# Three reorderings in a fused attention, MLP and mixture-of-experts kernel: rank products behind a down chunk, a table read during the pad row, block 0 in steps of one, one, two

## The diff under test

Block 0's hidden chunks are grouped (0), (1), (2,3), (4,5), ... instead of (0,1), (2), (3), (4,5), ...; there are nine steps either way. With one chunk in step 0, the third score product of that step goes to its place in the other steps. On TensorE the rank products of the last block come after the first down chunk of expert 0's first tile. SyncE reads expert 0's tile count and first slot before it waits for the pad row, not after. On GpSimd the first y store comes before the pad rows of experts 1 to 7.

```diff
 def hidden_steps(first):
     if first:
-        return [(0, 1), (2,), (3,)] + [(j, j + 1) for j in range(4, NJ, 2)]
+        return [(0,), (1,)] + [(j, j + 1) for j in range(2, NJ, 2)]
     return [(j, j + 1) for j in range(0, NJ, 2)]
...
             sp.wait_ge(table_ready, 1)
             pad(sp, 0, pad_first)
+            n, first = expert_table(sp, 0)
             sp.wait_ge(pad_first, 16)
             sp.wait_ge(row_out, 16 * QB * NB)
...
-            n, first = expert_table(sp, 0)
             with sp.Fori(0, n) as i:
...
             pool.wait_ge(table_ready, 1)
+            store_y(0)
             for e in range(1, E):
                 pad(pool, e, pad_out)
-            store_y(0)
             pool.wait_ge(row_out, 16 * QB * NB)
             load_weights(2)
...
-                    late = lead == 0 and i == 0
+                    late = lead == 0 and i == 0 and len(js) > 1
...
                     expert_up(1, range(2, KC))
+                    expert_down(range(0, 1))
                     ranks(last, count=True)
+                    expert_down(range(1, 2))
                 else:
                     expert_up(1, range(1, KC))
-                expert_down(range(0, 2))
+                    expert_down(range(0, 2))
                 transpose_hidden(1)
```

## What the kernel has to compute

```python
# 4 x 8 heads, 768 positions, head size 64; 4 sink keys and a window of 128
scores = q @ k.T / sqrt(64);  keep = (pos_k < 4) | ((rel >= 0) & (rel < 128))
x = softmax(where(keep, scores, -1e9)) @ v          # to [3072, 512]
h = maximum(x @ w_in, 0);  x = (h * h) @ w_out      # 512 -> 2048 -> 512
logits = x @ w_gate                                 # 8 experts
e_idx = argmax(logits, axis=1)
gate = softmax(logits)[e_idx]
eom = 1 / (1 + exp(-(x @ w_output_gate)))
for e in range(8):                                  # top-1 expert, 512 -> 1024 -> 512
    ye = maximum(x[e_idx == e] @ w1[e], 0) @ w2[e]
    out[e_idx == e] = gate * eom[:, e] * ye
```

## Baseline

| what | us |
|---|---|
| time, median of 3 runs (lowest, highest) | 1100.84 (1100.43, 1104.41) |
| the profiled execution's own time | 1100.15 |
| its span | 1098.7 |
| TensorE busy | 1077.3 (98%) |
| VectorE, ScalarE, GpSimd busy | 688.2, 546.3, 284.4 |
| TensorE waits for `kl` (low part of the keys), 2 times, longest at 69.04 | 2.8, longest 2.21 |
| TensorE waits for `xg`, once, at 760.67 | 1.46 |
| TensorE's granted clock in 68-70, 70-72, 72-74, 74-76 | 1.00, 0.59, 0.56, 1.00 |
| load of expert 1's first rows into `xg`: issue, time to landing | 765.84, 6.7 |
| y values of the first tile written (`yrow`): start, duration | 752.14, 0.74 |
| store of the first y tile on GpSimd: start, duration | 761.91, 1.02 |
| first weight load of expert 2 on GpSimd | 762.93 |

### Its profile

One profiled execution on the slowest core, in us unless ns is written; L12 is line 12 of the kernel. 1 busy time (PEld: TensorE's weight loads), 2 busy tenths in 40 slices (PEclk: granted clock), 3 DMA queues, 4 the chain that ended last, 5 costly groups with the idle time before them and its releaser, 6 DMA issues.

```text
span 1098.7 us, 18093 instructions
## 1 busy us (share of the span) xinstructions
PE 1077.3 (98%) x5820; PEld 934.6 (85%) x5821; DVE 688.2 (63%) x1608; ACT 546.3 (50%) x1304; POOL 284.4 (26%) x448
## 2 busy tenths in 40 slices
PE   7989999999999999999999999999999999999998
PEld 5879899999989889989989989987788887788886
DVE  5788877876877876787786763655646222834222
ACT  5667664655564665465556443443645222733222
POOL 4623232423332332242333230104122000310010
PEclk9999999999999999999999999999999999999999
DMA  8434212221312131222131104325765111821110
GB/s 207 127 127 156 71 49 67 83 66 45 92 56 65 55 95 45 75 73 66 45 104 44 50 30 172 113 70 204 259 229 191 47 39 41 287 85 39 48 36 32
DMA packets 43914, 103.94 MB, mean 95 GB/s; under 512 B 10303, under 2 KB 17343, under 8 KB 43841
## 3 DMA queue, kind: packets, MB, share of 16 engines
q1 hardware_dynamic: 29184, 52.38, 16.3%
q0 software_dynamic: 11632, 39.62, 9.9%
q10 hardware_dynamic: 3024, 11.01, 3.2%
HBM read 87.75 MB, written 16.29 MB: 95 GB/s over the span
## 4 chain that ended last, share of the span: by engine, by line
PE 91%; DVE 5%; ACT 1%; DMA 1%; issue 1%; SPq 0%; POOL 0%; DVEq 0%; ACTq 0%; POOLq 0%
PE triple L791 23%; PE triple L805 23%; PE triple L1006 14%; PE triple L983 13%; PE double L715 3%; PE triple L762 3%; PE double L993 2%; PE triple L750 2%; PE double L820 2%; PE triple L727 1%; PE triple L961 1%; PE triple L993 1%; PE double L813 1%; DVE wset L1327 1%; PE double L741 1%
## 5 line engine op out<-in xcount | busy, mean ns | idle before, releaser
L791 PE MATMUL triple<-xthi,wset 128*128 128x384 f32 x1024 | 289.5, 342 | 0.7 <-DVE xtlo L1415 0.5
L805 PE MATMUL triple<-wset,h2hi 128*128 128x512 f32 x768 | 249.0, 406 | 0.0
L791 PEld LDWEIGHTS triple<-xthi,wset 128*128 128x128 f32 x1024 | 188.2, 188 | 6.0 <-DVE xtlo L1415 3.3
L1006 PE MATMUL triple<-wset,eht 128*128 128x512 f32 x672 | 175.0, 402 | 0.0
L791 PE MATMUL triple<-xtlo,wset 128*128 128x384 f32 x512 | 173.2, 338 | 0.0
L983 PE MATMUL triple<-wset,ext 128*128 128x512 f32 x672 | 166.6, 397 | 0.0
L805 PEld LDWEIGHTS triple<-wset,h2hi 128*128 128x128 f32 x768 | 137.7, 190 | 22.9
L1134 ACT ACTIVATE r<-triple 128x384 f32<-128x384 f32 x128 | 62.3, 486 | 183.9 <-PE triple L791 183.7
L805 PE MATMUL triple<-wset,h2lo 128*128 128x512 f32 x384 | 152.2, 396 | 0.0
L983 PEld LDWEIGHTS triple<-wset,ext 128*128 128x128 f32 x672 | 124.1, 188 | 25.6
L1006 PEld LDWEIGHTS triple<-wset,eht 128*128 128x128 f32 x672 | 122.0, 189 | 25.3 <-issue 0.5
(11 more groups left out here) (194 smaller groups left out, 1628.6 us busy)
## 6 DMA issues: line engine op xcount, KB each, us to landing
raw_qk<-qk SPq DMA_DIRECT2D x55, 454.0 KB, 3.3
stage<-w_exp POOLq DMA_DIRECT2D x48, 512.0 KB, 5.6
xg<-expert_rows SPq DMA_DIRECT2D x29, 257.0 KB, 2.7
raw_v<-v SPq DMA_DIRECT2D x55, 128.0 KB, 2.3
mlp_stage<-w_mlp ACTq DMA_DIRECT2D x13, 512.0 KB, 4.0
stage<-w_exp SPq DMA_DIRECT2D x8, 512.0 KB, 6.6
stage<-w_exp ACTq DMA_DIRECT2D x8, 512.0 KB, 3.7
raw_vs<-vs SPq DMA_DIRECT2D x8, 256.0 KB, 3.0
```

What stands on the lines that cost most here:

```text
L791: mm = pe.matmul(up[j % 2][:, 0:BT], w_in[:, a, j // 2, c, P * (j % 2):P * (j % 2) + P], xt[par][b][:, c, :], start=c == 0 and (a, b) == P ...
L805: mm = pe.matmul(acc[q][:, :], h2[a][:, j % 2, P * q:P * q + P], w_out[:, b, j, :], start=j == 0 and (a, b) == PASSES[0], stop=j == NJ - 1 ...
L1006: mm = pe.matmul(yps[:, :], eht[a][:, P * c:P * c + P], w2[par][:, b, c, :], start=c == 0 and (a, b) == PASSES[0], stop=c == FC - 1 and (a ...
```

## On the chip

About level: a run takes 0.22% more time than it did.

The kernel became slower, by little: 1104.13 us median against 1101.54 of the kernel before on the same chips (22 runs each), ratio 1.0022 with a 95% interval of 1.0014 to 1.0031. Against the kernel before that is +2.6 us, where the forecast was -1.2. The profiled execution took 1102.96 us, its span 1101.5, 2.8 us more than before.

The account below looks back on a forecast made before the run. The prediction took TensorE to bound the kernel, 1077.3 of 1098.7 us busy. It summed 1100.8 - 1.0 (block 0) - 0.2 (tail) = 1099.6 us, range 1097.6 to 1101.8.

Parts of the forecast that it names:

- Block 0: First block, regrouped steps: about +0.3 us from moved stalls, -1.3 us from a clock drop that probably goes; together -1.0 us.
- Rank products: Last block on TensorE: a down chunk of about 0.7 us covers the 0.42 us wait for the one-hot, -0.4 us.
- table read: SyncE, inside the pad's flight: expert 0's row load comes 1.3 us or more earlier, TensorE's wait mostly goes, -1.3 us.
- The late pads: GpSimd, y store ahead of pads: last pad near 763, expert 1's first row load lands near 774.
- that gives back the 1.7 us, perhaps a little more: At expert 1's first row load: its late landing cancels TensorE's arrival about 1.7 us early, at 771.7 instead of 773.37.
- tail: Net effect once the row load comes late: between -1.7 and +1.0 us, likeliest 0 to -0.3.
- way to slower: Clock drop merely moves into step 0, and late pads hold the row load over 1 us more than won: 1102.5 us.

## Looking back

### Why the prediction was wrong

The forecast was 1099.6 us, 1097.6 to 1101.8, a little faster. Measured were 1104.13 us, ratio 1.0022 (1.0014 to 1.0031). The main cause is the first y store ahead of the seven pad rows on GpSimd: with that one part undone the kernel takes 1099.93 us, and with that one part alone, on the kernel before, 1105.80 us (ratio 1.0037). The store waits for its data, so the pads behind it go out later, and with them the load of expert 1's first rows; TensorE waited 3.10 us for that load.

- **Block 0: the sum came near, but neither of its two terms did.** The forecast was about 0.3 us more waiting, since VectorE's work stays the same, and 1.3 us less slow clock, since a chunk fills the gap ahead of it: -1.0 us. The profiles show -0.78 us from the first up product to the last block's logits, yet by other terms: TensorE's idle time fell by 0.61 us, and its busy time, in which slow clock shows, by 0.17 us only. The slow clock did not vanish: it moved to step 0, behind new waits of 1.51 and 0.38 us, and the mean granted clock over the first 45 us from the first up product is 0.96 in both kernels. That the sum fits is in part luck. The steps do save time: alone they gave 1099.96 us, ratio 0.9985 (0.9975 to 0.9995). One profile puts a price of 0.6 to 0.7 us on the slow clock in step 0: a kernel with the same steps that differs only in the expert stage had the same two waits there but kept 1.00, and took 697.11 us for this stretch, where the four other profiles with these steps took 697.69 to 697.81.
- **Rank products (-0.4 us) and table read (-1.3 us): right as local waits, nothing measurable as time.** The forecast was that TensorE no longer stands for the one-hot and, with the row load 1.3 us earlier, hardly for `xg` at the third tile. Both waits went, and TensorE stood 2.23 us earlier at the third tile. But the two moves alone gave ratio 1.0001 (0.9991 to 1.0012), which leaves room for at most 1 us of gain. TensorE arrives early at a place whose time is set by the landing of the second y store: in that run it waited 0.80 us for VectorE, which had stood 4.55 us for this store, and 1.13 us came back between the third and fifth tile. The profiled execution of that run also had a stretch at half clock behind the logits, so its span is no measure of the rest.
- **The late pads: the right mechanism, a term sized too small. This is the step that failed.** The forecast had the last pad near 763 and the load landed near 774; they came at 762.91 and 774.50. The step is "that gives back the 1.7 us, perhaps a little more", a tail between -1.7 and +1.0 us, of which the sum took -0.2. Measured from the last block's logits the tail is +2.38 us in the profiled execution: the fourth tile begins 1.02 us later than before (35.59 us against 34.57) and itself takes 1.36 us longer (14.01 against 12.65). For the first part the forecast did not follow its own times: a load that lands at 774, where TensorE had gone on at 773.37, makes +0.6 us and not -0.2, and with the times of the kernel before from last pad to row load (4.85 us) and to its landing (6.7 us) a last pad at 763 gives 774.5. The second part it had left out: TensorE's idle time of 3.10 us has its own price behind it, slow clock, 0.50 and 0.67 granted from 774 to 778 where it had been 1.00. I had charged that very price in block 0, for a wait of 2.21 us, and not here. The forecast's way to slower, 1102.5 us, had both things that came, the clock drop moved into step 0 and the late load, and it too left out the slow clock behind the load.
- **By the medians the price is higher than in this one profile.** The store's new place costs 4.2 us, or 4.0 by the ratios. The profiled execution is one of the cheaper ones: the changed kernel's runs spread from 1101.65 to 1107.52 us, the kernel before's from 1099.53 to 1104.41. In a longer execution, of the kernel with the y store alone moved (1109.06 us; its median is 1105.80), the load's flight was 8.09 us instead of 6.52, TensorE's wait 4.08 us, and the tile behind it 15.32 us.
- **A second limit that I had not looked for.** With expert 1's rows loaded as soon as their own pad has landed, TensorE's wait for them vanishes, yet the kernel takes 1103.60 us, ratio 1.0025 (1.0011 to 1.0039). Then the second y store sets the time: issued behind eight weight loads of 512 KB, it takes 11.65 us, VectorE waits 7.19 us for it and TensorE 3.44 us for VectorE. With this store ahead of the weight loads as well, the kernel takes 1098.86 us, ratio 0.9975 (0.9965 to 0.9985), and TensorE has no wait left in the expert stage.

How much a flight is stretched can be read off directly. The load of expert 1's first rows, 257 KB, took 3.1 us when issued at 762.52, ahead of the weight loads, in the kernel with both y stores ahead of them. It took 6.52 us in the changed kernel, issued at 767.98 with the eight weight loads on their way; the DMA engines' share was 1.02 and 1.05 from 770 to 774, at 414 and 420 GB/s. The Trainium skill, "DMA: Bandwidth & Descriptors", section "Issuing engines are not separate DMA queues", says that transfers of ScalarE, SyncE and GpSimd run on the same 16 engines and interleave. The trace agrees: the load was on SyncE's queue and the weight loads on GpSimd's, and it was stretched all the same. It still came past them sooner than a y store of 256 KB that GpSimd issued behind them at 768.04, which took 12.3 us. The store is a transfer of another kind, so these two do not show what the queue alone is worth.

The Trainium skill, "TensorE: Matmul & The Clock Gate", section "What's actually happening", says that a gate lets through only part of the clock pulses, by how busy TensorE has lately been. The trace agrees here: 0.50 behind the wait of 3.10 us, 1.00 in the same stretch of the kernel before.

Not settled: why the row load's flight was 6.52 us in this execution and 8.09 in that of the kernel with the y store alone moved. No run varied the traffic alone.

### What to carry to other kernels

Before a wait is taken away, look at the next transfers that TensorE will meet, and at their slack: here the next row load had 0.8 us, less than the 1.7 us that were to be won. In an engine's queue of issues, put first what is waited for first: a short store or load behind a burst of weight loads took 6 to 12 us of flight here instead of 3, and one that stands in front but has to wait for its data holds up all behind it. Price a wait together with the slow clock that may follow it.

### What the runs showed that I had not expected

- An indirect y store issued right behind eight loads of 512 KB takes long to land: 11.65 us in the kernel where expert 1's rows wait for their own pad alone, and 11.1 us already in the kernel before, whose two other y stores between 750 and 790 us took 2.8 and 2.3 us. The second limit was there before the change, only without a wait of TensorE behind it.
- TensorE's clock can fall without a wait ahead of it in the profile. In three of the eight profiles the granted clock fell right behind the 24 narrow matmuls (128 x 16) of the last block's logits, while TensorE counted as busy. With rank products and table read alone it fell to 0.75, 0.50 and 0.90 in the stretches from 742 to 748; with both y stores ahead of the weight loads to 0.67, 0.50 and 0.97 from 740 to 746; with the first y store alone moved, where the rank products stand as before, to 0.57 and 0.58 from 744 to 748. In the kernel before all stretches from 738 to 748 have 1.00. In the first of these, expert products of three matmuls took 1.49 us there, and 0.94 us later in the same tile. From the logits to the second tile's transposes it took 8.47 us against 7.02 in the changed kernel, so this chance alone is worth about 1.4 us between two executions.
- The length of a wait moves between executions too: the wait for `xg` at the third tile was 1.46 us in the kernel before and 0.55 us with block 0's steps alone changed, although nothing there differs.
